# A redesign by pairs of heads in a kernel that interleaves windowed attention with two feed-forward networks

## The chip, the cores and the metric

The kernel runs on one core of one Trainium2 chip. The metric is device time in microseconds (us), the median of three executions. A profiled execution gives the trace; its span is the time from the first to the last instruction on the core.

## The reference, cut to what matters

```python
# q, k, v: 2 batches, 8 heads, 768 positions, head size 64, float32
scores = scale * np.matmul(q, k.transpose(0, 1, 3, 2))
keep = is_sink | in_window              # first 4 keys, or the 128 latest
scores = np.where(keep, scores, -1000000000.0)
a = np.exp(scores - np.max(scores, axis=-1, keepdims=True))
a = a / (np.sum(a, axis=-1, keepdims=True) + 1e-09)
attn_out = np.matmul(a, v)
x = attn_out.transpose(0, 2, 1, 3).reshape(1536, 512)
h = x @ w_in                            # 512 -> 2048
g = np.where(h >= 1, h, np.where(h <= -1, 0.0, (h + 1) ** 2 / 4))
x = g @ w_mid                           # 2048 -> 512
out = (1 / (1 + np.exp(-(x @ w_gate))) * (x @ w_val)) @ w_out   # 512 -> 1536 -> 512
```

The number of sinks (4) and the window (128) are inputs. A general branch (class General) computes other values of them; it is not entered for these inputs.

## The kernel before, in words

The 1536 tokens form three tiles of 512. Tile 0 lies in batch 0, tile 1 takes two query blocks of batch 0 and two of batch 1, tile 2 lies in batch 1. A *segment* is the part of a tile in one batch, a *job* one head of one segment, a *unit* one block of 128 queries of a job; each tile has 32 units. All products of the networks, and the scores, are taken as three (or two) products of rounded parts: every operand is cut into a high part (rounded, fp32r) and a low part (the rest).

One list of steps is written out ahead (class Order, lines 72 to 344), and every engine walks this list in order and does what is its own; semaphores tie the engines together. So the place of a step in the list sets the order on each engine's queue.

Per job: SP loads q and k (load_k L893, load_q L972), q and k twice, into both halves of the partitions; ScalarE cuts the high part of q (L762), VectorE the high part of k (L615) and the low part of q (L620), GpSimd the low part of k (L873). Per unit: TensorE makes the scores of 260 keys (L499, L500); VectorE adds the mask, scales and takes the minimum of the negatives (L661); ScalarE takes the exponential with its sum (L779); TensorE turns the two blocks of the result (L514), and the sinks' columns after a job's last unit (L517, gathered by VectorE in L672); ScalarE, or VectorE for every other unit of tile 0, copies them out (L790, L683); TensorE weighs the values (L536, sinks in L541). After a job's last unit VectorE inverts the sums and scales the result (L694, L697, L702). When a whole tile is done, TensorE turns it (L551), ScalarE and VectorE copy it to xT (L797, L709), ScalarE cuts the high part (L827) and VectorE the low one (L715).

The networks run in chunks of 128 hidden columns: for each of 16 (12) chunks four "up" steps (two times four in the second network) and four "down" steps, three products of 512 columns each (L474 to L476). A *place* is one such step. ScalarE, VectorE and again ScalarE and VectorE work on a chunk between up and down (L836, L723, L730, L845, L735). Weights are loaded by SP into three staging buffers, cut by ScalarE (high, L810) and GpSimd (low, L885) into slots: 13 early ones and 19 that take the attention's memory when that has ended.

The attention of tile 0 stands alone (one unit per place), with one filler product of 512 columns after each unit's weighing and 16 ahead. The attention of tiles 1 and 2 stands beside the first network of the tile before: a unit every 3.5 places, each step of a unit at its own lag, as in

```python
due.append((at + turn_lag, 3, lambda u=u: self.turn_prob(u)))
due.append((at + weigh_lag, 4, lambda u=u: self.weigh(u)))
```

PSUM has eight banks. Beside the network scores (ring S) and turned probabilities (T) share bank 2, weighted values (O) have bank 3, the up products 0 and 1, the down products 4 to 7; alone, S has banks 0 and 4. The turned x takes T and O in turn. The next user of a bank waits for the last reader of the one before.

Of the kernel before, what the change touches and what calls it, by code (L numbers as in the profile page):

```python
# [21 lines left out]
EARLY, LATE, STAGES, GDEPTH, PTN, OUTS = 13, 19, 3, 3, 3, 4  # L22
FILLERS, FILL_BANK = 16, 5
LAG = 2
CUT_BESIDE, CUT_AFTER = 3, 2


class Geometry:


    def __init__(self, heads, hd, seq, batch, dm, d1, d2):
# [16 lines left out]
        self.maxq = max(len(s[2]) for s in self.segments)  # L48
        self.maxk = max(s[2][-1] - max(s[2][0] - 1, 0) + 1 for s in self.segments)
        self.maxs = max(len(self.outside(s[2])) for s in self.segments)  # L50

    def job(self, j):
        s, hb = self.jobs[j]
        t, b, qbs = self.segments[s]
        return s, hb, t, b, qbs, max(qbs[0] - 1, 0)

# [6 lines left out]
    def with_sinks(self, j):  # L63

        return sum(bool(self.outside(self.job(i)[4])) for i in range(j + 1))

# [5 lines left out]
class Order:  # L72


    def __init__(self, geo):
# [3 lines left out]
        self.made = {}  # L79
        self.copier = {}  # L80
# [67 lines left out]
    def cut_weights(self):  # L148
# [3 lines left out]
        self.slot_free[n] = self.last_of_slot.get(slot)  # L152
        self.add("cut", n)
        self.cut_no[(net, t, f, kind)] = n
        self.owner[slot] = (side, net, self.geo.nt - 1 if (kind, f) in self.resident else t, f)
        if n + STAGES < len(self.loads):
            self.add("stage", n + STAGES)
# [15 lines left out]
    def turn_prob(self, u):  # L173
        j, n = self.geo.units[u]
        b = self.take_bank("T", ("turn", u))
        who = "vector" if self.geo.job(j)[2] == 0 and n % 2 == 0 else "scalar"
        self.copier[u] = (who, self.count(f"s_probT_{who}"))
        self.add("turn", u)
        self.emptied[b] = (f"s_probT_{who}", self.copier[u][1])

    def weigh(self, u):
        j, n = self.geo.units[u]
        if n == 0:
            self.take_bank("O", ("weigh", j))
        self.add("weigh", u)
        if u == self.geo.last_unit(j):
            self.emptied[self.bank[("weigh", j)]] = ("s_norm", j + 1)

    def turn_x(self, t, kc):
        b = self.take_bank("T" if kc % 2 == 0 else "O", ("turn_x", t, kc))  # L190
        who = "scalar" if kc % 2 == 0 else "vector"
        self.add("turn_x", t, kc)
        self.emptied[b] = (f"s_xT_{who}", self.count(f"s_xT_{who}"))

    def attention(self, t, pace, high_lag, cut_lag, gather_lag, turn_lag, weigh_lag, x_lag):
# [5 lines left out]
        def later(j):  # L201
            self.add("low", j + 1)
            if j + 3 < len(geo.jobs):
                self.add("load", j + 3)

        for m, u in enumerate(units):
            j, n = geo.units[u]
            at = m * pace
            due.append((at, 0, lambda u=u: self.scores(u)))
            if n == 0 and j + 1 < len(geo.jobs):  # L210
                due.append((at + high_lag, 1, lambda j=j: self.add("high", j + 1)))
                due.append((at + cut_lag, 1, lambda j=j: later(j)))
                s, hb = geo.jobs[j]
                if hb == 1 and s + 1 < len(geo.segments):
                    due.append((at, 2, lambda s=s: self.add("values", s + 1)))
            if u == geo.last_unit(j) and geo.outside(geo.job(j)[4]):
                due.append((at + gather_lag, 3, lambda j=j: self.add("gather", j)))
            due.append((at + turn_lag, 3, lambda u=u: self.turn_prob(u)))
            due.append((at + weigh_lag, 4, lambda u=u: self.weigh(u)))
        end = (len(units) - 1) * pace + weigh_lag  # L220
        for kc in range(geo.kc):
            due.append((end + x_lag * (kc + 1), 5, lambda kc=kc: self.turn_x(t, kc)))
# [4 lines left out]

    def cut_x(self, net, t):
        self.add("cut_x", net, t, self.steps_up)
# [937 lines left out]
```

## Time and profile before

| what | value |
|---|---|
| median of 3 executions | 714.25 us (714.22 to 715.68) |
| the profiled execution | 715.2 us |
| its span | 712.6 us |
| granted TensorE clock, mean | 0.99 of full |
| TensorE busy | 690.7 us, 97% |
| VectorE busy | 326.1 us, 46% |
| ScalarE busy | 299.2 us, 42% |
| GpSimd busy | 232.0 us, 33% |

The profiled execution is 2.6 us longer than its span and 0.95 us above the median. In the trace PE is TensorE, DVE VectorE, ACT ScalarE, POOL GpSimd, SP SyncE. Products are pipelined: the start of the next one tells more than the duration of one.

### The profile page before, as it was taken

The page shows a single profiled execution, that of the slowest core. Times are in us where ns is not written, and L with a number is a line of the kernel's source. Part 1 is how long each engine was busy: PE and PEld are TensorE (multiplying, and loading weights), DVE is VectorE, ACT ScalarE, POOL GpSimd, SP SyncE. Part 2 cuts the span into 40 slices and gives each one's busy share as a digit, 9 for nine tenths or more (in the row PEclk, how much of TensorE's full clock was granted, in tenths as well). Part 3 has the DMA queues.
Part 4 walks back from the last instruction along what each step waited for, and adds up shares of the span by engine and source line. Part 5 has one row for each costly group of instructions (what it writes and reads, how often), then busy time and mean ns, then how long its engine had stood idle before and what let it go on. Part 6 is the DMA issues. An engine that isn't in the chain of part 4 may idle for free.

```text
span 712.6 us, 9127 instructions
## 1 busy us (share of the span) xinstructions
PE 690.7 (97%) x3330; PEld 560.2 (79%) x3336; DVE 326.1 (46%) x672; ACT 299.2 (42%) x679; POOL 232.0 (33%) x179
## 2 busy tenths in 40 slices
PE   7898999999899999999999999999999999999998
PEld 4676887888778877888887878888888888888886
DVE  7795766676665566446554732111221122211121
ACT  3685555655554555446455551112421122411122
POOL 4473124554521354327488660002400010400011
PEclk7999999999999999999999999999999999999999
DMA  8653223535231231214355341000220001400001
GB/s 219 190 147 102 70 66 91 174 111 161 75 98 50 78 108 46 74 45 132 90 163 161 106 144 32 1 0 30 79 99 1 0 16 30 148 16 0 1 16 59
DMA packets 63132, 57.52 MB, mean 81 GB/s; under 512 B 4688, under 2 KB 47696, under 8 KB 63088
## 3 DMA queue, kind: packets, MB, share of 16 engines
q1 hardware_dynamic: 62928, 56.68, 27.2%
q8 instruction: 27, 0.44, 0.3%
q10 hardware_dynamic: 160, 0.26, 0.1%
q14 instruction: 17, 0.14, 0.1%
HBM read 53.77 MB, written 3.15 MB: 80 GB/s over the span
## 4 chain that ended last, share of the span: by engine, by line
PE 81%; DVE 8%; ACT 3%; DMA 3%; POOL 2%; issue 2%; DVEq 0%; ACTq 0%; POOLq 0%
PE bank L474 23%; PE bank L476 22%; PE bank L475 22%; PE bank L536 4%; PE bank L514 2%; PE bank L499 2%; POOL weight_low_early L885 2%; PE bank L541 1%; DVE half_activated L723 1%; PE bank L500 1%; DMA weight_stage<-in_w_val 1%; DVE q_cut L620 1%; DVE x_low L715 1%; ACT weight_high_early L810 1%; DMA weight_stage<-in_w_in 1%
## 5 line engine op out<-in xcount | busy, mean ns | idle before, releaser
L885 POOL TENSOR_TENSOR weight_low_early<-weight_stage,weight_high_early 128x512 fp32r<-128x512 f32 x119 | 161.9, 1365 | 389.5 <-ACT weight_high_early L810 389.0
L730 DVE TENSOR_TENSOR g_full<-bank,half_activated 128x512 f32<-128x512 f32 x84 | 58.0, 691 | 189.1 <-PE bank L476 161.8
L474 PE MATMUL bank<-x_high,weight_high_early 128*128 128x512 f32 x312 | 127.1, 408 | 2.9 <-issue 2.4
L476 PE MATMUL bank<-x_high,weight_low_early 128*128 128x512 f32 x312 | 122.6, 393 | 0.0
L475 PE MATMUL bank<-x_low,weight_high_early 128*128 128x512 f32 x312 | 122.5, 393 | 0.0
L845 ACT CAST g_high<-g_full 128x512 fp32r<-128x512 f32 x84 | 51.9, 618 | 111.1 <-DVE g_full L730 110.6
L735 DVE TENSOR_TENSOR g_low<-g_full,g_high 128x512 fp32r<-128x512 f32 x84 | 72.3, 860 | 48.7 <-ACT g_high L845 47.9
L810 ACT CAST weight_high_early<-weight_stage 128x512 fp32r<-128x512 f32 x119 | 72.4, 615 | 35.1 <-PE bank L476 10.9
L779 ACT ACTIVATE prob<-neg_scores,neg_max 128x260 f32<-128x260 f32 (+1 forms) x96 | 47.4, 493 | 80.9 <-DVE neg_max L661 80.4
L474 PE MATMUL bank<-g_high,weight_high_early 128*128 128x512 f32 x192 | 79.6, 415 | 0.0
L476 PE MATMUL bank<-g_high,weight_low_early 128*128 128x512 f32 x192 | 75.3, 392 | 0.0
L475 PE MATMUL bank<-g_low,weight_high_early 128*128 128x512 f32 x192 | 75.0, 391 | 0.0
L474 PEld LDWEIGHTS bank<-x_high,weight_high_early 128*128 128x128 f32 x312 | 59.1, 189 | 15.2 <-issue 4.3
L476 PEld LDWEIGHTS bank<-x_high,weight_low_early 128*128 128x128 f32 x312 | 58.9, 189 | 12.7
L474 PE MATMUL bank<-x_high,weight_high_late 128*128 128x512 f32 x168 | 66.5, 396 | 0.3 <-ACT half_activated L839 0.3
L873 POOL TENSOR_TENSOR k_low<-k_raw,k_high 128x528 fp32r<-128x528 f32 (+3 forms) x32 | 43.0, 1345 | 71.8 <-DVE k_high L615 71.8
L475 PE MATMUL bank<-x_low,weight_high_late 128*128 128x512 f32 x168 | 66.4, 395 | 0.0
L476 PE MATMUL bank<-x_high,weight_low_late 128*128 128x512 f32 x168 | 66.4, 395 | 0.0
L475 PEld LDWEIGHTS bank<-x_low,weight_high_early 128*128 128x128 f32 x312 | 59.1, 189 | 9.0
L723 DVE SCALAR_TENSOR_TENSOR half_activated<-half_activated 128x512 f32<-128x512 f32 x48 | 48.3, 1007 | 36.9 <-ACT half_activated L836 36.8
L839 ACT ACTIVATE half_activated<-bank 128x512 f32<-128x512 f32 x36 | 21.5, 597 | 103.6 <-PE bank L476 103.6
L536 PEld LDWEIGHTS bank<-values,probT 128*128 128x128 f32 x352 | 52.8, 194 | 6.8 <-ACT probT L792 1.2
(92 smaller groups left out, 1062.6 us busy)
## 6 DMA issues: line engine op xcount, KB each, us to landing
weight_stage<-in_w_mid SPq DMA_DIRECT2D x42, 256.0 KB, 2.7
weight_stage<-in_w_in SPq DMA_DIRECT2D x40, 256.0 KB, 2.7
weight_stage<-in_w_out SPq DMA_DIRECT2D x20, 256.0 KB, 2.6
weight_stage<-in_w_gate SPq DMA_DIRECT2D x18, 256.0 KB, 2.8
weight_stage<-in_w_val SPq DMA_DIRECT2D x18, 256.0 KB, 2.9
q_raw<-in_qT SPq DMA_DIRECT2D x30, 128.0 KB, 3.0
out<-out_stage SPq DMA_DIRECT2D x12, 256.0 KB, 2.1
k_raw<-in_kT SPq DMA_DIRECT2D x16, 165.0 KB, 3.0
```

What stands on the lines that cost most here:

```text
L474: ten.matmul(dst, lhs[0], rhs[0], start=first, stop=False)
L475: ten.matmul(dst, lhs[0], rhs[1], start=False, stop=False)
L476: return ten.matmul(dst, lhs[1], rhs[0], start=False, stop=last)
L536: done = ten.matmul(o[:, n * HD:(n + 1) * HD], probT[:, u % PTN, c * P:(c + 1) * P], values[:, i, qbs[n] - 1 + c - k0, head], start=n == 0 ...
L723: vec.scalar_tensor_tensor(out=half[:, i, :], in0=half[:, i, :], scalar=1.0, in1=half[:, i, :], op0=ALU.min, op1=ALU.mult).then_inc(sem["s ...
L730: vec.tensor_tensor(gfull[:, i, :], bk[:, :], half[:, i, :], ALU.max if net == 0 else ALU.mult).then_inc(sem["s_full"], 1)
L735: vec.tensor_tensor(gl[:, g % GDEPTH, :], gfull[:, g % 2, :], gh[:, g % GDEPTH, :].bitcast(F32), ALU.subtract).then_inc(sem["s_g_low"], 1)
L779: sca.activation(prob[:, i, n, cols], negS[:, u % 4, cols], ACT.Exp, bias=nmax[:, i, n:n + 1], scale=-1.0, accum_out=rsum[:, i, n:n + 1]). ...
L810: sca.copy(slot_high[slot], wstage[:, n % STAGES, :]).then_inc(sem["s_weight_high"], 1)
L845: sca.copy(gh[:, g % GDEPTH, :], gfull[:, g % 2, :]).then_inc(sem["s_g_high"], 1)
L873: gps.tensor_tensor(klow[:, i, 0:nk], kraw[:, i, 0:nk], khigh[:, i, 0:nk].bitcast(F32), ALU.subtract).then_inc(sem["s_low_k"], 1)
L885: gps.tensor_tensor(slot_low[slot], wstage[:, n % STAGES, :], slot_high[slot].bitcast(F32), ALU.subtract).then_inc(sem["s_weight_low"], 1)
```

## The change

The attention is done by pairs of heads. The jobs are ordered by tile, pair, segment, head. What the diff shows in order:

- Each step of a unit has a due time of its own for each engine (ALONE for tile 0, BESIDE for tiles 1 and 2), where before one time held for TensorE's step and what the others do for it. Beside the network the exponential stands 2.8 places behind its scores, the copy 5.9, the weighing 8.5, the norm 8.9 behind the last unit of a pair, the loads of values 10.6.
- Values are loaded for one pair (128 columns) of one tile into three buffers, each load as two conditional DMAs of which one moves data. The loads of sink rows are a step of their own.
- Both heads of a pair share one PSUM bank of weighted values; one turn, copy and product for the sinks of a pair (with zeros between the heads), one norm per pair, and then the pair's x is turned, cast by ScalarE and subtracted by VectorE straight from the bank. xT is gone; x_high and x_low hold all three tiles. At the end of the first network they are written from the down banks in the same way.
- In tile 0 scores have three banks. ScalarE copies all turned probabilities. The low part of q is on GpSimd, save for jobs 0 and 1. q is loaded once, to 64 partitions; k by one broadcast DMA.
- Job 0 is loaded and cut in two pieces; ScalarE takes its high k. The limits take fewer steps, the masks are made by products with a constant.
- The fillers are 8 and 3 ahead of the scores, none between units.
- In tile 0 five weights are cut, by VectorE; the first stages are placed at units 8, 10 and 12. The first two chunks run their first three up steps ahead of the fourth. There are 18 late slots.

```diff
-EARLY, LATE, STAGES, GDEPTH, PTN, OUTS = 13, 19, 3, 3, 3, 4
-FILLERS, FILL_BANK = 16, 5
+EARLY, LATE, STAGES, GDEPTH, PTN, OUTS, VALUES = 13, 18, 3, 3, 3, 4, 3
+EARLY_QUERIES = 2
+FILLERS, LATER_FILLERS, FILL_BANK = 8, 3, 5
+ALONE = dict(scores=0, neg=.5, exp=1, high_q=.1, high_k=.1, low_q=.6, low_k=.6, load=1, gather=1.9, turn_sinks=3.2, copy_sinks=3.5, weigh_sinks=4.3, turn=2.1, copy=2.5,
+             weigh=4, norm=4.6, turn_x=6.3, high_x=6.6, low_x=7.1, values=4.1, sinks=1.5)
+BESIDE = dict(scores=0, neg=.3, exp=2.8, high_q=.5, high_k=-.9, low_q=1.15, low_k=1.75, load=2, gather=3, turn_sinks=6, copy_sinks=6.1, weigh_sinks=8, turn=5.25,
+              copy=5.9, weigh=8.5, norm=8.9, turn_x=10.5, high_x=10.8, low_x=10.7, values=10.6, sinks=10.1)
+FIRST_STAGES, FIRST_CUTS = (8, 10, 12), (17, 21, 25, 29, 33)
...
-        self.jobs = [(s, hb) for s in range(len(self.segments)) for hb in range(self.hpb)]
+        self.per = P // hd
+        self.jobs = [(s, kc * self.per + n) for t in range(self.nt) for kc in range(self.kc)
+                     for s in range(len(self.segments)) if self.segments[s][0] == t for n in range(self.per)]
...
+        if j > 0:
+            return [(0, nq, 0, nk)]
+        return [(0, 2 * P, 0, 2 * KB), (2 * P, nq, 2 * KB, nk)]
...
     def weigh(self, u):
...
+        pair = self.geo.pair_of(j)
+        if ("weigh", pair) not in self.bank:
+            self.emptied[self.take_bank("O", ("weigh", pair))] = ("s_norm", pair + 1)
         self.add("weigh", u)
...
+        b = self.take_bank("X", ("turn_x", t, kc))
         self.add("turn_x", t, kc)
-        self.emptied[b] = (f"s_xT_{who}", self.count(f"s_xT_{who}"))
+        self.emptied[b] = ("s_x_low0", t * self.geo.kc + kc + 1)
...
+            place(at, "scores", action=lambda u=u: self.scores(u))
+            place(at, "neg", u)
+            place(at, "exp", u)
...
+            if last and j == geo.jobs_of(t, kc)[-1]:
+                place(at, "norm", pair)
+                place(at, "turn_x", action=lambda kc=kc: self.turn_x(t, kc))
+                place(at, "high_x", t, kc)
+                place(at, "low_x", t, kc)
...
-        self.layout = {"S": [0, 4], "T": [2, 6], "O": [3, 7]}
+        self.layout = {"S": [0, 4, 1], "T": [2, 6], "O": [3, 7], "X": [5]}
...
-            if what == 4:
-                self.add("fill")
...
-                    self.layout = {"S": [2], "T": [2], "O": [3], "up": [0, 1]}
-                    self.beside = self.attention(t + 1, pace=3.5, high_lag=0.5, cut_lag=1.75, gather_lag=3,
-                                                 turn_lag=5.25, weigh_lag=8.5, x_lag=1.5)
+                    self.layout = {"S": [2], "T": [2], "O": [3], "X": [3], "up": [0, 1]}
+                    self.beside = self.attention(t + 1, pace=3.5, **BESIDE)
...
+                if f == 0:
+                    self.up(net, t, 0, "in", 0, geo.kc - 1)
+                    self.up(net, t, 1, "in", 0, geo.kc - 1)
+                self.up(net, t, f, "in", geo.kc - 1)
...
+                elif kind == "low_x":
+                    t, kc = at
+                    own.wait_ge("s_x_high0", t * KC + kc + 1)
+                    vec.tensor_tensor(x_low(t, kc), bank[order.bank[("turn_x", t, kc)]][:, :],
+                                      x_high(t, kc).bitcast(F32), ALU.subtract).then_inc(sem["s_x_low0"], 1)
...
+                gps.tensor_tensor(qcut[HD:P, i, q1:q2], qraw[:, i, q1:q2], qcut[0:HD, i, q1:q2].bitcast(F32),
+                                  ALU.subtract).then_inc(sem["s_low_q"], 1)
...
+                    for source, wanted in ((v, usual_limits), (x_general, unusual))[pair == 0:]:
+                        syn.dma_start(values[:, i, place:place + nk, :], source[b, k0 * P:(k0 + nk) * P, cols].rearrange(
+                            "(n p) c -> p n c", p=P), cond=wanted).then_inc(sem[f"d_v{i}"], 16)
```

## Rows read from the trace of the kernel before

**Rows 1.** The page: busy time of the engines, share of the span, instructions.
```profile
PE 690.7 (97%) x3330; PEld 560.2 (79%) x3336; DVE 326.1 (46%) x672; ACT 299.2 (42%) x679; POOL 232.0 (33%) x179
```
**Rows 2.** Windows by stage: stretch, length, busy us per engine, PEclk, DMA share, GB/s.
```profile
21.00:59.00 38.00, 33.58 (x241) 27.36 (x244) 32.99 (x103) 28.43 (x90) 24.68 (x19) 1.00 0.56 157
64.20:187.30 123.10, 122.07 (x645) 99.96 (x646) 81.47 (x208) 66.88 (x179) 43.99 (x36) 0.99 0.35 102
187.30:316.00 128.70, 124.65 (x664) 100.26 (x663) 73.31 (x161) 68.88 (x172) 47.83 (x33) 1.00 0.26 76
316.00:404.00 88.00, 87.53 (x386) 72.17 (x386) 50.52 (x54) 47.82 (x83) 58.63 (x43) 1.00 0.45 128
```
**Rows 3.** Timeline, job and tile ends: start, length, engine, line [idle before, releaser].
```profile
20.80 0.48 PE L541 MATMUL bank<-values_sink,probT 8*128 8x128 f32 x2
...
58.73 0.48 PE L541 MATMUL bank<-values_sink,probT 8*128 8x128 f32 x2
...
59.80 1.97 PE L551 MATMUL bank<-identity,x_tokens 128*128 128x128 f32 x16 [0.59 <-DVE x_tokens L702]
60.50 0.59 ACT L797 COPY xT<-bank 128x512 f32<-128x512 f32 x1 [2.40 <-PE bank L551]
...
63.41 2.50 DVE L715 TENSOR_TENSOR x_low<-xT,x_high 128x512 fp32r<-128x512 f32 x4 [0.91 <-ACT x_high L827]
...
64.20 0.47 PE L474 MATMUL bank<-x_high,weight_high_early 128*128 128x512 f32 x1 [2.43 <-issue]
```
**Rows 4.** Windows of 4 us, columns as in rows 2 (busy PE, PEld, DVE, ACT, POOL).
```profile
8.00:12.00 4.00, 1.72 (x7) 1.21 (x7) 3.67 (x15) 1.00 (x3) 0.96 (x2) 0.74 1.00 322
16.00:20.00 4.00, 4.00 (x20) 3.50 (x20) 2.55 (x7) 2.34 (x7) 1.21 (x1) 0.50 1.06 274
64.00:68.00 4.00, 3.79 (x11) 3.14 (x12) 3.24 (x8) 1.84 (x5) 1.04 (x1) 0.57 0.00 0
```
**Rows 5.** Instructions grouped by line and shape: busy us, mean ns, idle before.
```profile
L661 DVE CUSTOM_DVE_ANT_0 neg_scores<-bank,bias_rest 128x260 f32<-128x260 f32 x64 | 27.3, 426 | 35.1 <-PE bank L500 34.2
L790 ACT COPY probT<-bank 128x256 f32<-128x256 f32 x72 | 26.6, 369 | 22.6 <-PE bank L514 16.8 <-PE bank L517 5.2
L620 DVE TENSOR_TENSOR q_cut<-q_raw,q_cut 64x512 fp32r<-64x512 f32 x16 | 17.4, 1090 | 5.5 <-ACT q_cut L762 5.2
L541 PE MATMUL bank<-values_sink,probT 8*128 8x128 f32 x32 | 7.7, 321 | 0.0
L541 PE MATMUL bank<-values_sink,probT 16*128 16x256 f32 x16 | 5.6, 426 | 0.0
L672 DVE COPY prob_sink<-prob 128x8 f32<-128x8 f32 x16 | 5.1, 319 | 0.2 <-issue 0.2
L615 DVE CAST k_high<-k_raw 128x528 fp32r<-128x528 f32 x8 | 5.0, 619 | 1.4 <-DMA k_raw<-in_kT 1.4
```
**Rows 6.** Timeline of ScalarE, two exponentials in a row.
```profile
44.58 0.51 ACT L779 ACTIVATE prob<-neg_scores,neg_max 128x260 f32<-128x260 f32 x1 [0.45 <-DVE neg_max L661]
...
45.13 0.51 ACT L779 ACTIVATE prob<-neg_scores,neg_max 128x260 f32<-128x260 f32 x1
```
**Rows 7.** Timeline, a GpSimd subtraction and a VectorE gather of 8 columns.
```profile
29.85 1.30 POOL L873 TENSOR_TENSOR k_low<-k_raw,k_high 128x528 fp32r<-128x528 f32 x1 [0.37 <-DVE k_high L615]
...
30.03 1.15 DVE L672 COPY prob_sink<-prob 128x8 f32<-128x8 f32 x1
```
**Rows 8.** Timeline of the start: first low part of k, first scores, first minimum.
```profile
6.87 1.79 POOL L873 TENSOR_TENSOR k_low<-k_raw,k_high 128x528 fp32r<-128x528 f32 x1 [3.15 <-DVE k_high L615]
...
8.91 0.30 PE L499 MATMUL bank<-k_high,q_cut 128*128 128x128 f32 x1 [1.31 <-POOL k_low L873]
...
9.89 0.29 DVE L661 CUSTOM_DVE_ANT_0 neg_scores<-bank,bias_first 128x128 f32<-128x128 f32 x1 [0.17 <-DVE bias_first L634]
```
**Rows 9.** TensorE's waits after 64.2 us: us in total, times, longest.
```profile
PE bank L499 <- ACT probT L790: 2.6, 4, 1.3
...
PE bank L514 <- DVE neg_max L661: 1.3, 3, 0.6
```

More of the change, by code:

```diff
@@ L55, in job, with values_of, jobs_of, last_job @@
         return s, hb, t, b, qbs, max(qbs[0] - 1, 0)
+    def values_of(self, t):
+        found, place = [], 0
+        for s, (tt, b, qbs) in enumerate(self.segments):
+            if tt == t:
+                k0 = max(qbs[0] - 1, 0)
+                found.append((s, b, k0, place, qbs[-1] - k0 + 1))
+                place += qbs[-1] - k0 + 1
+        return found
+    def jobs_of(self, t, kc):
+        return [j for j, (s, hb) in enumerate(self.jobs) if self.segments[s][0] == t and hb // self.per == kc]
+    def last_job(self, s):
+        return max(j for j, (x, _) in enumerate(self.jobs) if x == s)
     def last_unit(self, j):
@@ L155, in cut_weights @@
         self.owner[slot] = (side, net, self.geo.nt - 1 if (kind, f) in self.resident else t, f)
-        if n + STAGES < len(self.loads):
-            self.add("stage", n + STAGES)
+        if n >= 1 and n - 1 + STAGES < len(self.loads):
+            self.add("stage", n - 1 + STAGES)
     def cut_of(self, net, t, f, kind):
@@ L199, in attention, with place @@
         due = []
[L201 to L204, printed above, removed]
+        def place(at, stage, *what, action=None):
+            due.append((at + lag[stage], len(due), action if action else lambda: self.add(stage, *what)))
         for m, u in enumerate(units):
             j, n = geo.units[u]
-            at = m * pace
-            due.append((at, 0, lambda u=u: self.scores(u)))
-            if n == 0 and j + 1 < len(geo.jobs):
[L211 to L219, printed above, removed]
@@ L220, in attention @@
-        end = (len(units) - 1) * pace + weigh_lag
-        for kc in range(geo.kc):
-            due.append((end + x_lag * (kc + 1), 5, lambda kc=kc: self.turn_x(t, kc)))
+            at, kc, b = m * pace, geo.jobs[j][1] // geo.per, geo.job(j)[3]
+            pair = t * geo.kc + kc
+            outside, last = geo.outside(geo.job(j)[4]), u == geo.last_unit(j)
+            place(at, "scores", action=lambda u=u: self.scores(u))
+            place(at, "neg", u)
+            place(at, "exp", u)
+            if n == 0 and j + 1 < len(geo.jobs):
+                begin = at + (2 * pace if j == 0 else 0)
+                for stage in ("high_q", "high_k", "low_q", "low_k"):
+                    place(begin, stage, j + 1)
+                if j + 3 < len(geo.jobs):
+                    place(begin, "load", j + 3)
@@ new lines, in attention @@
+            if n == 0 and j == geo.jobs_of(t, kc)[0] and pair <= geo.nt * geo.kc - VALUES:
+                place(at, "values", pair + VALUES - 1)
+            if outside and b not in self.sinks_seen:
+                self.sinks_seen.add(b)
+                place(at, "sinks", b)
+            if last and outside:
+                place(at, "gather", j)
+            place(at, "turn", action=lambda u=u: self.turn_prob(u))
+            place(at, "copy", u)
+            place(at, "weigh", action=lambda u=u: self.weigh(u))
@@ new lines, in attention @@
+            if last and j == geo.sinks_of(pair)[0][-1]:
+                place(at, "turn_sinks", action=lambda pair=pair: self.turn_sinks(pair))
+                place(at, "copy_sinks", pair)
+                place(at, "weigh_sinks", pair)
+            if last and j == geo.jobs_of(t, kc)[-1]:
[3 more added lines that the diff above has]
+                place(at, "low_x", t, kc)
@@ L532, in _ @@
-                    if n == 0:
-                        opened(("weigh", j))
+                    pair, h, place = geo.pair_of(j), hb % geo.per, geo.place_of(j, n)
+                    base, = [p for x, _, _, p, _ in geo.values_of(t) if x == s]
+                    first = j == geo.jobs_of(t, pair % KC)[0] and n == 0
+                    o = bank[order.bank[("weigh", pair)]]
+                    own.wait_ge("s_probT", u + 1)
+                    own.wait_ge(f"d_v{pair % VALUES}", values_landed(pair))
@@ L636, in _ @@
+            low_q(0, 1)
             for step in order.steps:
```

692 lines of the change are left out of this document (354 added, 338 removed).

## The prediction

> **What bounds the kernel now.** I read the busy shares first. TensorE is busy 690.7 of 712.6 us [rows 1], so the reader should ask not which engine is the bound but in which stretch TensorE does something other than the 2448 products of the two networks. The windows by stage answer that [rows 2]. The stage that holds nothing but network (316 to 404 us) takes 88.0 us for 384 products, 0.229 us each; 2448 of them are 561 us, which the change does not touch. The other 152 us are three things: the attention of tile 0 alone, until the first product of the network at 64.20 us [rows 3]; the attention of tile 1 beside the network (123.1 us less 372 x 0.229 = 85.2, so 37.9 us); and that of tile 2 (128.7 less 88.0, so 40.7 us).
>
> Next the timeline of tile 0. The first head's last sink product starts at 20.80, the eighth's at 58.73 [rows 3]: seven jobs (a job is one head, four units of 128 queries) in 37.9 us, 5.42 us each. In that stretch VectorE is busy 33.0 of 38.0 us, TensorE 33.6 (fillers included), ScalarE 28.4 [rows 2]. VectorE, in order and with waits between, sets the pace. After it come 5.5 us in which the whole tile is turned, copied and cut [rows 3]: TensorE does 1.97 us of that and then idles 2.43 us. The clock windows show what that idling costs: in 64 to 68 us the granted clock is 0.57, mostly the lower of the two levels (1.2 GHz), so some 1.7 of those 4 us are lost [rows 4].
>
> **Part by part.** *Start.* Today the first scores wait for the low part of all 528 key columns, 1.79 us on GpSimd, and the first minimum starts at 9.89 [rows 8]. The first job's loads and cuts are split after two blocks (264 columns, so about 0.9 us), ScalarE takes the first cut of k, the limits take fewer steps, and the masks no longer need their last steps. I take the first minimum at 7.4 us (bounds 6.5 and 9.9).
>
> *First job.* From 9.89 to 20.80 are 10.9 us, at a granted clock of 0.50 to 0.74 [rows 4]. Its four fillers go; each is a 512-column product, about 0.45 us at half clock (twice 0.229). I take 9.1 us.
>
> *The other seven jobs.* VectorE loses the low part of q (1.09 us), half of the probability copies and one of two norm chains, and gains one subtraction for x per pair (2.50/4 = 0.63 us [rows 3]) and five weight casts in the tile. Four minima at 0.43, one cut of k (0.6), a gather of 0.3, half a norm and half a subtraction (about 0.9), a share of the casts (0.4): 3.9 us a job [rows 5]. ScalarE gets all copies: four exponentials at 0.55 from start to start [rows 6], four copies at 0.37, one cut of q (0.6, as many columns as that of k), shares of the sink copy and of the cast of x (0.4): 4.7 us. TensorE, from tile 2: 40.7 less 3.9 of waits [rows 9] over 32 units is 1.15 us a unit, so at most 4.6 us a job, without fillers. GpSimd does the low parts of k and q (1.3 us for k [rows 7]; q has as many columns) and 0.6 weights: 3.5 us. Three engines lie almost level, so the pace cannot be the largest sum exactly; a third bank for scores (three instead of two) and the later places let them run apart. I take 4.8 us a job, the value near ScalarE's sum; bounds are 4.1 (ScalarE's copies and casts overlap their neighbours by 0.1 us each, so that VectorE's sum and little more decides) and 5.4 (no gain).
>
> *End of tile 0.* x is now turned pair by pair, so only the last pair is left: 1.07 us from sink product to turn and a quarter of 1.97 us [rows 3], 1.6 us. Its cast (0.59) and subtraction (0.63) lie under 18 products of the first two chunks (4.1 us); were that cover gone, they would cost 1.5 us. First product of the network at 7.4 + 9.1 + 33.6 + 1.6 = 51.7 us: **-12.5** (bounds -18 and -6). TensorE no longer idles for 2.4 us there, so the clock should stay up: **-1.7** (or 0).
>
> *Sinks beside the network.* One product for two heads instead of two: 4 x 0.321 less 2 x 0.426 is 0.43 us a pair; for tile 2 the doubled width is put at 0.64 each (another 0.21 for twice the added columns), again 0.43 [rows 5]. Eight pairs give 3.4, and eight turns fewer about 1.0 (1.97/16 each). These durations overlap their neighbours: **-3.0** (bounds -4.4 and -1.5).
>
> *Ends of tiles 1 and 2.* The cut of a whole x tile goes, and with it the crowd on ScalarE and VectorE in which scores waited for copies and minima: 3.9 us of TensorE's waits after 64 us [rows 9]. I take **-3.0** (bounds -3.9 and 0). xT and its copies vanish; they lay off TensorE's path elsewhere.
>
> *New waits.* Beside the network one bank now holds the pair's weighted values and then its turned x. Each pair's first weigh therefore waits until the x of the pair before is cast and subtracted. By the due times the turn comes at place 35 and that weigh at 37 of a pair's 28: between them TensorE has two places (2 x 0.69 us) and scores (0.24), 1.6 us. Needed are about 0.2 to see the turn, 0.59, 0.63 and two hand-overs, 1.7 us, if ScalarE and VectorE stand ready. They are busy 54 and 66% of the stretch of tile 1 [rows 2], with network operations up to 1 us between, so the queue adds 0 to 1.5 us. Six such waits at 0.6 are 3.6. Behind the waiting weigh stand the next turn and the network's products, all of TensorE. The turn itself waits for the norm, due two places after the last weigh: 0.2 each, 1.6 in all; the sink turn and the following scores have one place where they had 1.75: 0.3. Together **+5.5** (bounds 0 and +14).
>
> *Queues.* SP gets one k and one q issue per job instead of two and, per pair, two conditional value issues per segment of which one moves data; no trace here shows a conditional transfer that is skipped. Bounds: as cheap as a q load's issue saved, or one more issue of about 1 us a pair on a queue that runs ahead; I take 0. Weights: five are cut before the network starts instead of the thirteen early slots, then one per three places against one needed per four, so the lead never shrinks; the eight later cuts add some 11 us to GpSimd beside tile 1, where it is busy 44 of 123 us [rows 2]. I take 0 (bounds 0 and +2). One late slot fewer means two more weight loads in the second network, where ScalarE and GpSimd are mostly idle: 0.
>
> *Sum.* -12.5 - 1.7 - 3.0 - 3.0 + 5.5 = -14.7. The profiled execution goes from 715.2 (span 712.6) to 700.5; the median stands 0.95 below it, so 714.25 becomes **699.5 us**.
>
> **Rivals.** *Engines run level without loss.* A job takes 4.1 us and the shared bank costs nothing: first product at 46.8, total -17.4 - 1.7 - 3.0 - 3.9 = -26, 688 us. For: the floors of all engines allow it. Against: today's pace is 15% above VectorE's busy time.
>
> *GpSimd in VectorE's way.* A gather of 8 columns took 1.15 us and ended with GpSimd's subtraction, which had begun 0.18 us before it [rows 7]; the mean of such gathers is 0.32 [rows 5]. GpSimd's share in tile 0 grows from 24.7 in 38.0 us [rows 2] to 3.5 in 4.8. If that eats what VectorE gives up, jobs stay at 5.4 and the first at 10.9: first product at 57.8, total -8.6, 705.5 us.
>
> The Trainium skill (SBUF — State Buffer, Who interferes with whom) says that VectorE and GpSimd share a port pair as an exclusive lock: whoever is second blocks fully. By that rule, if each of some three cuts, gathers and norms a job met a whole subtraction, the total would be 722 us. The trace agrees in kind (1.15 us once), not in frequency (0.32 in the mean).
>
> As a mechanism of this kernel that is three full waits of 1.3 us a job: 3.9 + 3.9 = 7.8 us, first product at 7.4 + 10.9 + 54.6 + 1.6 = 74.5, +10.3 - 1.7 - 3.0 - 3.0 + 5.5 = +8, 722 us. The gathers' mean of 0.32 us [rows 5] speaks against it: a full wait each would make it 1.3 and more.
>
> *The shared bank stalls TensorE at every pair.* From 2.5 us a pair on, eight pairs eat the 20.2 us gained, and this decides the sign. With idling of 2.4 us and the 1.7 us of low clock that followed such idling at 61.8 us [rows 3, 4], a pair costs 4.1 us, total -20.2 + 32.8 = +12.6, 727 us. For: the slack is short of the need. Against: it needs ScalarE and VectorE late by 2 us each time, more than their longest single operation.
>
> *No fillers, low clock.* The change would then not do what it says: 32 units at 2 x 1.15 us, first product at 82.6, +18 us, 732 us. In 8 to 20 us the clock was low with TensorE half idle at first, and by 20 us it rose after 4 us of full work [rows 2, 4]; at the low clock TensorE has 9 us a job and is the bound, so it works without pause. It should right itself.
>
> The Trainium skill (TensorE: Matmul & The Clock Gate, What's actually happening) says that the low clock is the default and activity releases it, which speaks against taking the fillers out; by that rule alone the total would be the 732 us. The trace agrees that pauses lower it and full work raises it.
>
> **How the numbers follow.** Forecast (694 to 705) 0.58; level engines (687 to 694) 0.17; GpSimd (705 to 712) 0.15; all cancels 0.02; slower 0.08 (bank 0.04, full lock 0.02, clock 0.02). Range 688 to 709, most of the first three cases. Faster 0.90, same 0.02, slower 0.08; 0.2% is about what a measurement of this kernel can tell from no change.
>
> **What would show it.** First network product near 52 us; sink products near 4.8 us a job (9.6 a pair) in tile 0; granted clock 1.0 from the first product on; TensorE waits at the first weigh of a pair for the subtraction of x, together under 6 us; stages of tiles 1 and 2 near 118 and 128 us. Jobs at 5.4 us with VectorE waiting inside small copies, or waits over 2 us a pair, would make it wrong.

## The result, and the profile after

The changed kernel takes **748.28 us** (median; 747.07 to 751.45) against 714.24 us before on the same chip, a ratio of 1.0483 (95% interval 1.0444 to 1.0522): slower by 34 us where 699.5 us, a gain of 15, was forecast. The profiled execution has a span of 745.3 us against 712.6.

First the busy shares and the chain that ended last, from the page of the changed kernel (engine, busy us, share, instructions; then shares of the span by engine, in the changed kernel and in the one before).

```profile
PE   697.9 (94%) x3263; PEld 564.7 (76%) x3263; DVE 268.5 (36%) x554; ACT 292.0 (39%) x671; POOL 260.6 (35%) x213
PE 67%; DMA 17%; POOL 6%; ACT 3%; issue 2%; DVE 2%; SPq 1%; POOLq 0%; ACTq 0%; DVEq 0%
PE 81%; DVE 8%; ACT 3%; DMA 3%; POOL 2%; issue 2%; DVEq 0%; ACTq 0%; POOLq 0%
```

TensorE is still busy 94% of the span, against 97% in [rows 1], and that is the trap of an average: part of that time is the same work at half the clock. The other two lines say more: DMA makes up 17% of the chain, where it made up 3% before.

Then the windows by stage: until the first product of the network, from there to tile 1's first, to tile 2's first, to the first product of the second network, to the end. These bounds are taken at the same event in every kernel below. In the kernel before they are 64.20, 187.28, 319.90 and 407.70 us, so its stages are 64.2, 123.1, 132.6, 87.8 and 304.9 us ([rows 2] cut the last ones a little earlier, at round places). The two rows of before that give the last two bounds:

```profile
319.90 0.39 PE L474 MATMUL bank<-x_high,weight_high_early 128*128 128x512 f32 x1
407.70 0.40 PE L474 MATMUL bank<-x_high,weight_high_late 128*128 128x512 f32 x1
```

And the stages of the changed kernel (window, its length, then for PE, PEld, DVE, ACT and POOL the busy time and the count of instructions, the granted clock, DMA share, GB/s):

```profile
0.00:75.00 75.00, 55.38 (x272) 46.17 (x272) 28.94 (x120) 35.16 (x117) 29.52 (x32) 0.68 0.34 102
75.00:215.33 140.33, 124.71 (x635) 99.26 (x634) 69.32 (x154) 69.44 (x183) 66.59 (x61) 0.95 0.33 95
215.33:352.50 137.17, 129.19 (x670) 101.94 (x668) 63.67 (x146) 69.71 (x173) 56.71 (x41) 0.99 0.24 71
352.50:441.00 88.50, 87.67 (x386) 71.94 (x385) 48.28 (x52) 45.94 (x79) 59.95 (x44) 1.00 0.45 129
441.00:745.30 304.30, 300.90 (x1309) 245.38 (x1307) 58.24 (x83) 71.70 (x120) 47.86 (x38) 1.00 0.14 42
```

The reader is to see where the 32.7 us are: 10.8 in tile 0 (75.0 against 64.2), 17.2 beside tile 1, 4.6 beside tile 2, and almost nothing where no attention runs. In tile 0 neither VectorE nor ScalarE is loaded: they work 28.9 and 35.2 of 75.0 us. TensorE's 55.4 us there are at a mean clock of 0.68.

What they wait for is in the timeline of tile 0 (selected rows: start, duration, engine, line, operation; in brackets the idle time before it and what ended it):

```profile
7.20 0.41 ACT L845 CAST k_high<-k_raw 128x264 fp32r<-128x264 f32 x1 [2.52 <-DMA k_raw<-in_kT]
11.00 0.41 ACT L845 CAST k_high<-k_raw 128x264 fp32r<-128x264 f32 x1 [3.39 <-DMA k_raw<-in_kT]
17.18 0.43 DVE L710 CAST k_high<-k_raw 128x528 fp32r<-128x528 f32 x1 [3.42 <-DMA k_raw<-in_kT]
17.45 0.62 ACT L840 CAST q_cut<-q_raw 64x512 fp32r<-64x512 f32 x1 [3.05 <-DMA q_raw<-in_qT]
24.14 0.43 DVE L710 CAST k_high<-k_raw 128x528 fp32r<-128x528 f32 x1 [4.13 <-DMA k_raw<-in_kT]
30.00 0.44 DVE L710 CAST k_high<-k_raw 128x528 fp32r<-128x528 f32 x1 [1.00 <-DMA k_raw<-in_kT]
```

The keys of the jobs arrive at 17.2, 24.1 and 30.0 us: one job's 264 KB every 6 to 7 us, slower than the 5.42 us that a job took before [rows 3]. The casts of k wait for their DMA all through tile 0. q comes right after k, the two being issued one behind the other. The DMA issues of the page (transfer, queue, count, size, median us to landing; the k row has no landing; the last two rows are of the kernel before):

```profile
weight_stage<-in_w_mid SPq DMA_DIRECT2D x42, 256.0 KB, 4.0
weight_stage<-in_w_in SPq DMA_DIRECT2D x40, 256.0 KB, 4.7
k_raw<-in_kT SPq DMA_DIRECT2D x8, 330.0 KB
q_raw<-in_qT SPq DMA_DIRECT2D x15, 128.0 KB, 10.0
...
weight_stage<-in_w_in SPq DMA_DIRECT2D x40, 256.0 KB, 2.7
q_raw<-in_qT SPq DMA_DIRECT2D x30, 128.0 KB, 3.0
```

In the kernel before the same sizes took 2.7 us (both weights) and 3.0 us (q). So it is not k alone: what is issued on SP's queue behind it lands late as well. One such place beside the network shows who pays:

```profile
190.55 0.62 ACT L903 CAST weight_high_early<-weight_stage 128x512 fp32r<-128x512 f32 x1 [7.37 <-DMA weight_stage<-in_w_in]
...
191.65 0.36 ACT L878 COPY probT<-bank 128x256 f32<-128x256 f32 x1
192.16 0.37 PE L637 MATMUL bank<-identity,prob_sink 128*16 128x128 f32 x1 [6.48 <-ACT probT L878]
```

ScalarE stood 7.37 us at a cast whose weights had not landed; a copy of probabilities that needs no weights stood behind it in the same queue, and TensorE idled 6.48 us for it. TensorE's waits for that copy are all in all 27.5 us (10.4 at the weigh, 8.8 at the sink turn, 8.3 at the scores) where a copy itself takes 0.36. With the idling goes the low clock: in tile 0 the granted clock is at the lower level (1.2 GHz) for most of 8 to 56 us, as in these two windows.

```profile
20.00:24.00 4.00, 2.57 (x12) 2.17 (x12) 0.01 (x2) 0.60 (x2) 0.00 (x0) 0.50 0.44 128
40.00:44.00 4.00, 4.00 (x22) 4.00 (x21) 1.47 (x5) 2.45 (x9) 1.45 (x2) 0.50 0.41 134
```

What changed in that DMA: k used to come by two transfers of 64 rows into the two halves of the partitions; now it is one, `unsqueeze(0).to_broadcast([2, HD, n])`, whose leading dimension is two with a stride of zero.

### The profile page after: what moved, and what is told of

It reads as the page before. It is cut to its first block, busy times and chain, and to the rows that moved or that the text cites. A ratio compares the mean times of both kernels' runs of the same rounds, so it can differ in the third digit from the quotient of the medians.

```text
span 745.3 us, 9018 instructions
## 1 busy us (share of the span) xinstructions
PE 697.9 (94%) x3263; PEld 564.7 (76%) x3263; DVE 268.5 (36%) x554; ACT 292.0 (39%) x671; POOL 260.6 (35%) x213
## 4 chain that ended last, share of the span: by engine, by line
PE 67%; DMA 17%; POOL 6%; ACT 3%; issue 2%; DVE 2%; SPq 1%; POOLq 0%; ACTq 0%; DVEq 0%
PE bank L575 20%; PE bank L576 20%; PE bank L577 20%; DMA weight_stage<-in_w_mid 6%; DMA q_raw<-in_qT 4%; DMA weight_stage<-in_w_in 3%; PE bank L625 3%; POOL weight_low_early L988 2%; POOL k_low L970 2%; PE bank L609 1%; DMA weight_stage<-in_w_gate 1%; POOL q_cut L962 1%; DMA k_raw<-in_kT 1%; PE bank L598 1%; PE bank L646 1%
## 5 line engine op out<-in xcount | busy, mean ns | idle before, releaser
L575 PE MATMUL bank<-x_high,weight_high_early 128*128 128x512 f32 x324 | 132.3, 408 | 3.7 <-DVE g_full L805 2.9
L577 PE MATMUL bank<-x_high,weight_low_early 128*128 128x512 f32 x324 | 127.3, 393 | 0.0
L576 PE MATMUL bank<-x_low,weight_high_early 128*128 128x512 f32 x324 | 127.1, 392 | 0.0
L921 ACT CAST g_high<-g_full 128x512 fp32r<-128x512 f32 x84 | 52.0, 619 | 125.0 <-DVE g_full L805 124.9
L625 PEld LDWEIGHTS bank<-values,probT 128*128 128x128 f32 x352 | 58.5, 219 | 25.6 <-ACT probT L878 12.3
L625 PE MATMUL bank<-values,probT 128*128 128x64 f32 x352 | 59.6, 295 | 10.8 <-ACT probT L878 10.4
L798 DVE SCALAR_TENSOR_TENSOR half_activated<-half_activated 128x512 f32<-128x512 f32 x48 | 42.4, 884 | 54.9 <-ACT half_activated L912 54.5
L576 PE MATMUL bank<-x_low,weight_high_late 128*128 128x512 f32 x156 | 61.7, 395 | 0.0
L577 PE MATMUL bank<-x_high,weight_low_late 128*128 128x512 f32 x156 | 61.6, 395 | 0.0
L575 PE MATMUL bank<-x_high,weight_high_late 128*128 128x512 f32 x156 | 61.6, 395 | 0.0
L878 ACT COPY probT<-bank 128x256 f32<-128x256 f32 (+1 forms) x96 | 33.7, 351 | 68.7 <-PE bank L609 67.9
```

What stands on the lines that cost most here:

```text
L575: ten.matmul(dst, lhs[0], rhs[0], start=first, stop=False)
L576: ten.matmul(dst, lhs[0], rhs[1], start=False, stop=False)
L577: return ten.matmul(dst, lhs[1], rhs[0], start=False, stop=last)
L625: done = ten.matmul(o[:, place * P + h * HD:place * P + (h + 1) * HD], probT[:, u % PTN, c * P:(c + 1) * P], values[:, pair % VALUES, base ...
L798: vec.scalar_tensor_tensor(out=half[:, i, :], in0=half[:, i, :], scalar=1.0, in1=half[:, i, :], op0=ALU.min, op1=ALU.mult).then_inc(sem["s ...
L878: sca.copy(probT[:, u % PTN, c0:2 * P], bk[:, c0:2 * P]).then_inc(sem["s_probT"], 1)
```

## The experiments

**Theory A**: that k load is the whole loss, and the rest of the redesign is a gain as forecast. **Rival B**: SP's queue is late for another reason, the conditional transfers of values. **Rival C**: the fillers that the change takes out leave TensorE at the low clock in tile 0, or the new order is slow by itself, whatever the loads do.

**The load alone, from both sides.** In the changed kernel k comes by two DMAs again:

```diff
-                    syn.dma_start(kraw[:, i, k1:k2], kT[h][...].unsqueeze(0).to_broadcast([2, HD, k2 - k1]))
+                    for rows in (slice(0, HD), slice(HD, 2 * HD)):
+                        syn.dma_start(kraw[rows, i, k1:k2], kT[h][...])
```

> The changed kernel with one edit undone: each load of k is again two DMAs of 64 partitions, not one DMA whose source has a leading dimension of 2 with step 0. Theory A (the broadcast DMA moves at about 33 GB/s, as 528 KB from 1.2 to 17.1 us show, and q and the weights queue behind it): q lands in about 3 us after its issue instead of 10.0, weights in 2.7 instead of 4.0 to 4.7, and the time falls by 35 to 55 us to 694 to 712. Theory B (values in pieces of 512 bytes by conditional DMAs hold up SP): nothing changes, 745 to 750. Theory C (the missing fillers leave TensorE at the low clock in tile 0): the landing times fall but the clock stays near 0.5 until 55 us, and the time only falls to 725 to 740.

Measured: **703.56 us** (702.18 to 707.36), ratio to before 0.9863 (0.9826 to 0.9900). In the kernel before, the same line the other way round, nothing else:

> The kernel before with one edit: each load of k is one broadcast DMA with a leading dimension of 2, as in the changed kernel; nothing else. Theory A: 264 to 330 KB a job at 33 GB/s are 8 to 10 us where a job of tile 0 takes 5.4, so tile 0 alone loses 20 us and the later tiles some; 732 to 755. Theories B and C: the loads have slack here, 713 to 718.

Measured: **747.63 us** (746.35 to 748.73), ratio 1.0467 (1.0440 to 1.0494). One line costs 44.7 us in the changed kernel and 33.5 in the old one, where fillers and order are untouched; and in E1, without the fillers, tile 0 has a mean clock of 0.93 instead of 0.68. C falls. In the old kernel q lands in 8.7 us instead of 3.0, and nearly all of the loss is in tile 0 (first product of the network at 93.0 us). E1's issues, beside those of the changed kernel above:

```profile
weight_stage<-in_w_mid SPq DMA_DIRECT2D x42, 256.0 KB, 2.8
weight_stage<-in_w_in SPq DMA_DIRECT2D x40, 256.0 KB, 3.0
k_raw<-in_kT SPq DMA_DIRECT2D x16, 165.0 KB, 3.0
q_raw<-in_qT SPq DMA_DIRECT2D x15, 128.0 KB, 3.1
```

**The conditional values.** The broadcast stays, and the values come unconditionally, one DMA instead of two:

```diff
-                    for source, wanted in ((v, usual_limits), (x_general, unusual))[pair == 0:]:
-                        syn.dma_start(values[...], source[...], cond=wanted)
+                    if pair > 0:
+                        syn.dma_start(values[...], v[...])
```

> The changed kernel with its broadcast loads of k, but values loaded by one plain DMA per segment instead of two conditional ones (the general branch would not get its values; it is not entered). Theory A: 742 to 750, since the queue of k stays. Theory B: falls by 20 us or more, below 728.

Measured: 755.2 us. That is one execution, so the 7 us above the changed kernel's median say little, but it is far from the 728 us that B asked for. E1 keeps the conditional transfers, and there q lands in 3.1 us. B falls.

**Which property of the load.** One DMA of 128 rows again, out of an array in memory that has the 64 rows twice, so that nothing is broadcast:

> The changed kernel, one DMA for each k load as it has it, but out of an array in memory that holds the 64 rows twice, so that the transfer has 128 rows and no leading dimension of two. Theory A (the leading dimension of two confines the transfer): k lands as in e1_two_k, 2 to 5 us after its issue, q in 2.5 to 4 us, the time is 696 to 708 us. Rival D (one large transfer of 128 partitions on one issue is what is slow, or what the queue serves late, whatever its form): as the changed kernel, 735 to 755 us, q landing 8 to 11 us.

Measured: **703.38 us** (701.29 to 706.55), k of 330 KB landing in 3.2 us, q in 3.2. One large DMA is no slower than two. That leaves two readings, the stride of zero or the leading dimension of two. Copies kept apart by padding give a small leading dimension without any stride of zero, and its size can be turned:

```diff
-  kT[h][...].unsqueeze(0).to_broadcast([2, HD, k2 - k1])
+  kT[h][HD:, ...].rearrange("(r d) c -> r d c", r=2)[:, 0:64, :]     (r = 2, 4, 8, 16; rows 64, 32, 16, 8)
```

> The changed kernel, each k load still one DMA into 128 partitions, but out of an array in memory that holds the 64 rows twice with one row of padding between the copies: the transfer has a leading dimension of two again, but no stride of zero, and it reads 128 different rows. Theory A (it is the leading dimension of two that confines the transfer to few DMA engines): as the changed kernel, 735 to 758 us, the first jobs' k (528 KB) landing near 17 us, 33 GB/s. Rival S (reading the same memory twice in one DMA, the stride of zero, is what is slow): as e5_k_twice_in_memory, 696 to 708 us.

> As e9_lead_2, with the 128 rows in four blocks of 32 with a row of padding behind each: a leading dimension of four. Theory A, if the engines are as many as the leading dimension: twice the rate of the changed kernel, about 66 GB/s, k of 330 KB in 6 to 8 us, and most of the loss gone, 702 to 722 us. If any small leading dimension is as bad as two: 735 us and more.

> As e9_lead_2 with eight blocks of 16 rows: a leading dimension of eight. Theory A: four times the rate, about 130 GB/s, k of 330 KB in 4 to 5 us, 698 to 710 us. If any small leading dimension is as bad as two: 735 us and more.

> As e9_lead_2 with sixteen blocks of 8 rows: a leading dimension of sixteen. Theory A: not confined, k of 330 KB in 2.5 to 4 us and the time of e5_k_twice_in_memory, 697 to 707 us. If the padding (rows that are not one run in memory) costs something by itself, it shows here: 710 us and more.

| leading dimension | time, us | q of 128 KB lands after, us |
|---|---|---|
| 2, stride of zero (changed kernel) | 748.28 | 10.0 |
| 2, padded | 748.68 | 10.3 |
| 4 | 724.71 | 7.0 |
| 8 | 705.76 | 5.2 |
| 16 | 707.13 | 3.9 |
| 128 (no small one) | 703.38 | 3.2 |

The rate is in the second cut of the first k (132 KB; in the changed kernel it starts 3.80 us after the first cut, at 11.00 and 7.20). With 2, 4 and 8, in this order, first and second cut of each:

```profile
7.56 0.41 ACT L845 CAST k_high<-k_raw 128x264 fp32r<-128x264 f32 x1 [2.88 <-DMA k_raw<-in_kT]
11.36 0.41 ACT L845 CAST k_high<-k_raw 128x264 fp32r<-128x264 f32 x1 [3.39 <-DMA k_raw<-in_kT]
...
5.91 0.41 ACT L845 CAST k_high<-k_raw 128x264 fp32r<-128x264 f32 x1 [1.20 <-DMA k_raw<-in_kT]
8.13 0.41 ACT L845 CAST k_high<-k_raw 128x264 fp32r<-128x264 f32 x1 [1.81 <-DMA k_raw<-in_kT]
...
5.10 0.41 ACT L845 CAST k_high<-k_raw 128x264 fp32r<-128x264 f32 x1 [0.42 <-DMA k_raw<-in_kT]
6.30 0.41 ACT L845 CAST k_high<-k_raw 128x264 fp32r<-128x264 f32 x1 [0.78 <-DMA k_raw<-in_kT]
```

3.80 and 2.22 us for the same 132 KB with 2 and 4: about 36 and 61 GB/s (135,168 bytes over each). The 1.20 us with 8 is no rate: the same step is 1.04 us with 16 and 1.17 with 128. For 8 the whole loads tell more. The packets recorded in the traces, one row of k each, show the second job's 264 KB under way for 5.6, 4.4, 2.4, 2.1 and 2.0 us with 2, 4, 8, 16 and 128, and at most 3, 6, 11, 15 and 15 packets in flight at once. The stride of zero is innocent; a leading dimension of 2, 4 or 8 limits the rate, and with 16 that load is as fast as with 128 (its loads of 330 KB land a little later, after 4.1 us against 3.2). (Where the dimension grows, the blocks shrink, from 64 rows to 8; E1's loads, 64 rows each without a leading dimension, are fast, so it is not the block of 64 rows that is slow.) The time with 4 is 3 us above its expected range and that with 16 just past the end of its own (707); they come from two and four executions, and 8, 16 and 128 can't be told apart by their times.

**What the rest of the change is worth** is read from E1: the redesign with a good k load. Its stages are 49.3, 127.4, 130.5, 88.9 and 304.3 us. Beside tile 1 it is slower than before (123.1; the row is that stage, and behind it the same stage of the next run, E4):

```profile
49.30:176.73 127.43, 121.30 (x635) 96.97 (x633) 70.24 (x154) 70.54 (x184) 67.90 (x62) 0.99 0.37 105
49.30:174.25 124.95, 120.62 (x634) 96.91 (x633) 70.47 (x154) 70.83 (x184) 68.24 (x62) 0.99 0.37 106
```

In E1, TensorE's longest wait there is the one of the last row:

```profile
48.87 0.66 PE L655 MATMUL bank<-identity,x_tokens 128*128 128x128 f32 x4 [0.95 <-DVE x_tokens L778]
49.28 0.48 PE L575 MATMUL bank<-x_high,weight_high_early 128*128 128x512 f32 x1
50.18 0.69 DVE L785 TENSOR_TENSOR x_low<-bank,x_high 128x512 fp32r<-128x512 f32 x1 [1.37 <-ACT x_high L890]
...
58.50 0.69 DVE L805 TENSOR_TENSOR g_full<-bank,half_activated 128x512 f32<-128x512 f32 x1
59.34 0.47 PE L575 MATMUL bank<-x_high,weight_high_early 128*128 128x512 f32 x1 [2.88 <-DVE g_full L805]
```

The change interleaves the first two chunks of the network (three of the four up steps of each, then the two last ones; an up step is three products), to cover the last block of x. That block was there by 50.9 us, but chunk 0 now ends behind chunk 1's first products, its combine ends at 59.2, and the third chunk has no bank until then. The next run puts the two chunks back in order:

```diff
-            if (net, t) == (0, 0) and f < 2:
-                if f == 0:
-                    self.up(net, t, 0, "in", 0, geo.kc - 1)
-                    self.up(net, t, 1, "in", 0, geo.kc - 1)
-                self.up(net, t, f, "in", geo.kc - 1)
-            else:
-                for kind in geo.kinds[net][:-1]:
-                    self.up(net, t, f, kind)
+            for kind in geo.kinds[net][:-1]:
+                self.up(net, t, f, kind)
```

> The changed kernel with two k loads again (as in e1_two_k), and with the first two chunks of the network in the old order: all four products of chunk 0, then all four of chunk 1, instead of three of each and then the two last. In e1_two_k the last product of chunk 0 started at 54.5 us, its combine ended at 59.2 us, and TensorE stood still from 56.3 to 59.3 us for the bank, with a lower granted clock until 63.7 us. Theory: the interleaved order is what makes chunk 0 late (x_low of the last block was there at 50.9 us, so nothing is won by the interleaving); then the wait of 2.9 us and most of the slow stretch go, and the time is 698 to 701.5 us. Rival: the third chunk waits for VectorE's queue whatever the order, then the wait only moves and the time is 702 to 706 us.

Measured: **699.51 us** (698.78 to 701.79), ratio to before 0.9814 (0.9786 to 0.9843), the fastest of all. The wait of 2.9 us is gone from the trace and the stage of tile 1 is 125.0 us instead of 127.4, the others the same within 0.2; the intervals of the two ratios overlap, and of the 4 us between the medians the traces show 2.6 (spans of 700.4 and 697.8). With k twice in memory and the chunks in order:

> e5_k_twice_in_memory with the first two chunks in the old order as in e4_up_in_order. If both theories hold the gains add: 694 to 701 us, the fastest of these. If the one large transfer is slow, 735 us and more; if the order of the chunks is worth nothing, as e5_k_twice_in_memory within 1.5 us.

Measured: 701.66 us (698.15 to 703.71). In the range, but it is no faster than E4: the issue that one DMA saves is worth nothing that can be measured. The order of the chunks shows again in tile 1's stage, 125.1 us against 127.4 with k twice in memory and the chunks interleaved.

Two further parts of the change, each put back on top of E4. The low part of q on VectorE instead of GpSimd (`EARLY_QUERIES = 99`):

> e4_up_in_order with the low part of every q on VectorE again instead of on GpSimd from the third job on (22 subtractions of 64x256 move). In e1_two_k GpSimd's subtraction takes 0.73 us for 64x256. If my charge for the turn of GpSimd in the shared port was real (VectorE's subtractions stretched beside GpSimd's), the time falls by 1 to 6 us against e4_up_in_order; if GpSimd had idle time for them and VectorE did not, it rises by 1 to 5 us; within 1 us either way the move is worth nothing here.

Measured: 702.60 us (701.25 to 706.25), 3.1 above E4 measured beside it; its ratio, 0.9843 (0.9821 to 0.9866), just overlaps that of E4. In its profiled execution, the slowest of the five, tile 0's jobs take 5.3 us and the first product is at 57.9 us, 8.6 later than in E4, while the stages behind it are no longer. And the later places of the change, taken back for two kinds of steps (`exp=1.3, values=4.1` instead of `exp=2.8, values=10.6` beside the network):

> e4_up_in_order with two of the places that the change chose later for the tiles interleaved with the network put back earlier: the exponential 1.3 places behind its scores instead of 2.8, and the transfer of a pair's values 4.1 places behind the pair's first scores instead of 10.6. Only the order on ScalarE and on SP differs. Theory L (the later places are worth something): ScalarE then stands waiting for the minimum of its exponential with weight casts and copies behind it, and SP for the last weigh of an older pair with weight loads behind it; the first product stays at 49 to 55 us, the stages of tiles 1 and 2 grow, 701 to 706 us. Rival N (both engines run ahead far enough, and the places do not matter): within 1.5 us of e4_up_in_order's 699.5 us. If earlier is better: below 698 us.

Measured: 702.77 us (700.01 to 706.25) where the kernel before took 715.71 beside it, ratio 0.9834 (0.9787 to 0.9881), against E4's 0.9814. Inconclusive: tile 1's stage is 125.9 us (E4 125.0) and tile 2's 133.6 (E4 130.5), tile 0's 48.1 (E4 49.3). The later places are worth between nothing and some 3 us.

## Why the prediction was wrong, point by point

**The step that failed is *Queues*.** It counted the issues of the k load ("one k and one q issue per job instead of two ... I take 0") and never asked how the one transfer that replaced two would run. That transfer costs 44.7 us, three times everything else in the sum together. The range bounded the number of instructions on SP and had no end for the transfer itself, though the trace of before showed no transfer of that shape. None of the rivals had it: those on the slow side (the bank at 727 us, the full lock at 722, the low clock at 732) rest on other mechanisms.

The rule stands in the Trainium skill (DMA: Bandwidth & Descriptors, Rules for kernel authors): an outermost dimension of c below 16, a leading zero-stride broadcast of c copies for instance, confines the whole DMA to at most c engines. The runs agree: 36 and 61 GB/s with 2 and 4, more with 8, hardly a limit with 16, and packets in flight that grow in step. It spoke against this change, and the prediction did not weigh it.

How a slow transfer of one operand becomes 45 us of program: a job's k (264 KB) arrives every 6 to 7 us. In tile 0 a job of the redesign needs 4.24 us (below), so the transfer becomes the pace, TensorE idles, and the granted clock is at its lower level for most of the stage. Beside the network a job has more time, but weights and q are queued behind k, the casts wait for them at the head of ScalarE's queue, and the copies that TensorE needs stand behind the casts. Against E1, 25.7 us are lost in tile 0, 12.9 beside tile 1, 6.7 beside tile 2.

**The other terms**, measured where k loads are in order. The span of E1 is 12.2 us shorter than before, that of E4 14.8, where the sum said 14.7; that E4's 699.51 us falls on the forecast of 699.5 is two errors that cancel, as the terms show:

| term | forecast | E1 | E4 |
|---|---|---|---|
| first product of the network | -12.5 | -14.9 | -14.9 |
| clock after the idling there | -1.7 | 0 | 0 |
| tile 1 (sinks, end, waits) | with tile 2: -0.5 | +4.3 | +1.9 |
| tile 2 | | -2.1 | -2.1 |
| the rest | 0 | +0.5 | +0.3 |

*Tile 0.* The first minimum starts at 7.91 us (forecast 7.4). The sink products of the four pairs stand at

```profile
21.78 0.69 PE L646 MATMUL bank<-values_sink,prob_sinkT 16*128 16x256 f32 x2
30.68 0.69 PE L646 MATMUL bank<-values_sink,prob_sinkT 16*128 16x256 f32 x2
39.72 0.69 PE L646 MATMUL bank<-values_sink,prob_sinkT 16*128 16x256 f32 x2
47.22 0.69 PE L646 MATMUL bank<-values_sink,prob_sinkT 16*128 16x256 f32 x2
```

so 25.4 us for six jobs, 4.24 each: nearer to the lower bound (4.1) than the 4.8 I took. The engines did not run level there:

```profile
21.78:47.22 25.44, 24.38 (x185) 21.27 (x184) 19.14 (x72) 21.84 (x77) 18.26 (x15) 1.00 0.58 165
```

TensorE is busy 24.4 of 25.4 us and lies nearest to the pace; ScalarE needs 3.6 us a job and VectorE 3.2, where the sums said 4.7 and 3.9. TensorE's own sum (at most 4.6) came out of a misread window: the stretch of [rows 2] from 187.3 to 316 us holds 366 products of the network, not 384, so tile 2's attention took 44.9 us, not 40.7, and the sum worked out the same way is 5.1; the 4.1 us measured are below both. The end is 2.1 us (forecast 1.6).

*Clock.* The gain of 1.7 us did not come. TensorE still waits 0.95 us before the last turn, in E1 as in E4 (the row at 48.87 above), and the window after it in E4, 48 to 52 us, has a clock of 0.57, as the one after the pause had before [rows 4].

```profile
48.00:52.00 4.00, 3.48 (x12) 3.05 (x13) 2.18 (x3) 1.41 (x3) 1.15 (x1) 0.57 0.23 69
```

*Shared bank.* Charged 3.6 us, in the rival 2.5 us and more a pair; measured in E1, beside tile 1, in full (engine, line, released by: us, times, longest):

```profile
PE bank L575 <- DVE g_full L805: 2.9, 1, 2.9
PE bank L655 <- DVE x_tokens L778: 1.6, 2, 0.8
PE bank L598 <- ACT probT L878: 0.8, 1, 0.8
PE bank L609 <- DVE neg_max L751: 0.5, 2, 0.2
PE bank L625 <- DVE x_low L785: 0.3, 1, 0.3
```

The first weigh of a pair (L625 behind `x_low`) waited once, 0.3 us; beside tile 2 not at all. The wait for the norm (L655) was charged as eight of 0.2 us and came as two of 0.8; that both make 1.6 is luck. The bank is shared as the prediction says, but the slack was enough. What did cost was the first row, which I had booked as a cover without price: "Its cast (0.59) and subtraction (0.63) lie under 18 products of the first two chunks".

*Sinks.* In tile 1's stage the sink turns and products are busy 3.9 us in E1 (1.1 and 2.8) against 6.1 before (2.2 and 3.9), in tile 2's 5.6 against 7.7: 2.2 us a tile, 4.4 for both, the upper bound of the term.

*GpSimd in VectorE's way.* The rival falls: with the low parts of q on GpSimd a job takes 4.24 us, not the 5.4 it asked for, and taking them off GpSimd again (E7) does not gain. Whether that costs 3 us the overlapping intervals leave open.

*Ends, waits and the stages of tiles 1 and 2.* The -3.0 for the ends did not come: scores and turns waited 3.9 us for copies and minima [rows 9] and wait 4.2 in E4. The other waits beside the two tiles are 3.0 us there, where +5.5 was charged. So the two terms were 2.5 us together in the forecast and are some 3.3 in E4. The forecast's signs do not fit its sum either: stages of 118 and 128 us would be 5.8 us less than in [rows 2], where its terms for them make 2.2. Measured in E4 are 125.0 and 130.5 us, against 123.1 and 132.6 before.

## What to carry over

Before a change merges two DMAs into one, write down the shape of the transfer: here its outermost dimension decided how fast it ran, and counting issues said nothing about that. A slow transfer is paid by whatever is issued behind it on the queue and by whatever stands behind the waiting instruction on its engine, so look for the releaser (a DMA) at the head of the queue and not at the copy that TensorE is shown to wait for. A cover that reorders work ("these products hide that cast") has a price where the first piece of the reordered work releases something: here the bank for the third chunk.

## What the runs showed of the hardware

- A small leading dimension is slow whether or not it has a stride of zero, and the rate follows its size (a job's 264 KB take 5.6, 4.4 and 2.4 us for 2, 4 and 8, and 2.1 for 16); the same bytes with 128 rows outermost, in one DMA, land as fast as in two.
- The low clock of tile 0 lasts differently long in like programs: in E4 the windows up to 48 us have 1.0, in E1 12 to 20 us have 0.61 and 0.53, and in the run with k twice in memory (E5) it holds until 32 us, below. The first product is at 49.3, 49.3 and 54.5 us. E8 has the same program as E5 up to that product, its clock is 1.0 from 20 to 44 us, and its first product is at 49.2: in these profiles the low clock costs nothing when it ends by 20 us, and some 5 us when it lasts to 32. What makes it last is not shown.

```profile
24.00:28.00 4.00, 4.00 (x16) 3.35 (x17) 3.05 (x9) 2.24 (x7) 2.17 (x2) 0.50 0.74 218
28.00:32.00 4.00, 4.00 (x23) 4.00 (x21) 1.99 (x7) 2.32 (x7) 0.40 (x1) 0.55 0.36 104
```

- A conditional transfer that is skipped costs SP 0.09 us where the one beside it that moves data takes 0.40 (E1):

```profile
62.30 0.40 SPq L1017 DMA_DIRECT2D values<-in_v  x1
62.95 0.09 SPq L1017 DMA_DIRECT2D values<-x_general  x1
```
